# Second copy of the rounded keys by DMA, and first-block low weight parts on GpSimd, in a fused attention and two-MoE-block kernel

**Profile.** One profiled execution on the slowest core, in us unless ns is written; L12 is line 12 of the kernel. 1 busy time (PEld: TensorE's weight loads), 2 busy tenths in 40 slices (PEclk: granted clock), 3 DMA queues, 4 the chain that ended last, 5 costly groups with the idle time before them and its releaser, 6 DMA issues.

```text
span 1009.4 us, 17176 instructions
## 1 busy us (share of the span) xinstructions
PE 991.1 (98%) x6442; PEld 920.4 (91%) x6442; DVE 488.8 (48%) x1204; ACT 417.3 (41%) x1009; POOL 239.2 (24%) x326
## 2 busy tenths in 40 slices
PE   6999999999999999999999999999999999999998
PEld 3666799999999999999999999999999999999997
DVE  6778877667766776646567443112112112112211
ACT  4657666666655665543344542112112112112111
POOL 7655555444444444336000000000000000000000
PEclk9999999999999999999999999999999999999999
DMA  9333311111111220012013200100000000001001
GB/s 331 138 132 103 106 60 65 64 64 64 64 42 61 64 64 27 1 53 74 2 43 105 84 22 1 32 1 8 24 0 16 16 0 24 7 0 31 0 0 31
DMA packets 23817, 51.04 MB, mean 51 GB/s; under 512 B 2124, under 2 KB 11340, under 8 KB 23752
## 3 DMA queue, kind: packets, MB, share of 16 engines
q1 hardware_dynamic: 23752, 50.19, 15.0%
HBM read 45.30 MB, written 4.87 MB: 50 GB/s over the span
## 4 chain that ended last, share of the span: by engine, by line
PE 93%; DVE 3%; ACT 2%; issue 1%; DMA 0%; DVEq 0%; ACTq 0%
PE ps L615 30%; PE ps L548 20%; PE ps L625 15%; PE ps L563 9%; PE ps L527 4%; PE ps L487 4%; PE ps L473 4%; PE ps L513 4%; PE ps L465 2%; PE ps L503 2%; DVE pT L883 1%; DVE xs L920 1%; DVE probs L865 0%; DVE qb L845 0%; ACT probs L666 0%
## 5 line engine op out<-in xcount | busy, mean ns | idle before, releaser
L615 PE MATMUL ps<-xc,wtile 128*128 128x384 f32 x1728 | 311.1, 336 | 0.0
L615 PEld LDWEIGHTS ps<-xc,wtile 128*128 128x128 f32 x1728 | 301.6, 188 | 5.1
L548 PE MATMUL ps<-xs,wtile 128*128 128x256 f32 x1728 | 228.9, 285 | 2.2 <-DVE xs L920 1.4
L548 PEld LDWEIGHTS ps<-xs,wtile 128*128 128x128 f32 x1728 | 214.2, 190 | 4.2 <-issue 1.6
L1042 DVE TENSOR_TENSOR prod_c<-ps,prod_c 128x384 f32<-128x384 f32 x72 | 40.2, 558 | 293.3 <-PE ps L615 293.3
L625 PE MATMUL ps<-wod,uc 128*128 128x512 f32 x648 | 160.7, 393 | 0.0
L625 PEld LDWEIGHTS ps<-wod,uc 128*128 128x128 f32 x648 | 120.5, 188 | 23.6 <-DVE uc L1045 1.3
L393 POOL TENSOR_SCALAR probs<-probs,row_inv 128x128 f32<-128x128 f32 (+2 forms) x144 | 82.3, 584 | 205.6 <-DVE row_inv L875 205.5
L666 ACT ACTIVATE probs<-probs,row_min 128x128 f32<-128x128 f32 (+2 forms) x144 | 84.1, 585 | 86.5 <-DVE row_min L865 85.8
L563 PE MATMUL ps<-us,w 128*128 128x256 f32 x864 | 115.7, 283 | 1.2 <-DVE us L974 1.2
L563 PEld LDWEIGHTS ps<-us,w 128*128 128x128 f32 x864 | 107.7, 189 | 2.6 <-DVE us L974 1.6
(11 more groups left out here) (80 smaller groups left out, 1024.7 us busy)
## 6 DMA issues: line engine op xcount, KB each, us to landing
qk_raw<-qk SPq DMA_DIRECT2D x32, 608.0 KB, 3.8
w_raw<-w_gv SPq DMA_DIRECT2D x12, 512.0 KB, 3.3
v_raw<-v_l SPq DMA_DIRECT2D x16, 320.0 KB, 4.3
out<-act_T SPq DMA_DIRECT2D x18, 256.0 KB, 2.7
w3T<-w3t SPq DMA_DIRECT2D x8, 512.0 KB, 8.4
w_raw<-w SPq DMA_DIRECT2D x8, 512.0 KB, 4.5
wo_raw<-wo SPq DMA_DIRECT2D x12, 256.0 KB, 2.6
wout<-w_out SPq DMA_DIRECT2D x4, 512.0 KB, 6.2
```

Of the source, the lines that this page charges most:

```text
L548: mm = pe.matmul(ps[:, up_bank(n), j * CB:(j + 1) * CB], up_w(t, a, j, kt), xs[:, c % 2, b, kt, :], start=(kt == 0 and x == 0), stop=(kt = ...
L615: mm = pe.matmul(ps[:, slot + j, 0:CC], up_w(t, a, j, kt), xc[:, b, kt, :], start=(kt == 0 and x == 0), stop=(kt == KT - 1 and x == 2))
```

**Old kernel.**

| | before |
|---|---|
| time, median of 3 (range) | 1012.06 us (1011.4 to 1014.33) |
| profiled execution | 1011.94 us, span 1009.4 us |
| TensorE matmul busy | 991.1 us (98%) |
| VectorE busy | 488.8 us (48%) |
| ScalarE busy | 417.3 us (41%) |
| GpSimd busy | 239.2 us (24%) |
| chain that ended last | PE 93%, DVE 3%, ACT 2%, issue 1% |

**Computes.**

```python
# attention: 4 batches x 8 heads, 576 tokens, head size 64
scores = q @ k.T / sqrt(D)
cum = np.cumsum(np.log(np.clip(f, 1e-4, 1.0)), axis=-1)
scores = np.where(causal, -1e9, scores + cum[..., :, None] - cum[..., None, :])
attn = softmax(scores)                     # sum + 1e-9
x = (attn @ v) -> [2304 tokens, 512]
# first block: w1, w2 512x1024, w3 1024x1024, w_out 1024x512
x = ((x @ w1) * (x @ w2)) @ w3 @ w_out
# second block: w_gate, w_val 512x1536, w_out 1536x512
xn = x / sqrt(mean(x * x) + 1e-6) * rms_g
out = (silu(xn @ w_gate) * (xn @ w_val)) @ w_out
```

**Change tried.** For heads from 2 on, GpSimd no longer rounds the keys a second time into `kb`; SyncE issues a DMA that copies `ka[0:64]` to `kb[0:64]`, and TensorE waits for it ahead of the head's first scores. The LO half of `wtile` in the first block is made by GpSimd in place of VectorE, in sixteen halves of 128x512, after GpSimd's other work of slots 11 to 20 and 24 to 29. ScalarE makes the HI part in the same halves, ahead of the slot's exponentials rather than at its end.

```diff
-    W12_SLOT = (13, 15, 17, 19, 21, 25, 27, 29)
+    W12_SLOT = (*range(11, 21), *range(24, 30))
...
+            def copy_k(h):
+                sp.wait_ge(k_hi, h + 1)
+                sp.dma_start(kb[0:64, h % 2, :].bitcast(F32), ka[0:64, h % 2, :].bitcast(F32)).then_inc(kb_in[h % 2], 16)
...
                 if grp == 0 and p >= 1:
                     load_cum(2 * p + 1)
+                    copy_k(2 * p + 1)
...
                 if grp == 3 and p + 1 < PAIRS:
                     load_cum(2 * p + 2)
+                    copy_k(2 * p + 2)
...
                 pool.tensor_copy(ka[:, side, :], raw).then_inc(k_hi, 1)
-                pool.wait_ge(k_hi, 2 * h + 1)
-                pool.tensor_copy(kb[0:64, side, :], raw[0:64, :]).then_inc(k_hi, 1)
-                pool.wait_ge(k_hi, 2 * h + 2)
+                pool.wait_ge(k_hi, h + 1)
+                if h < 2:
+                    pool.tensor_copy(kb[0:64, side, :], raw[0:64, :]).then_inc(k_twice, 1)
+                    pool.wait_ge(k_twice, h + 1)
...
+            def w12_lo_part(i):
+                t, half = i // 2, slice(i % 2 * KT * P, (i % 2 + 1) * KT * P)
+                pool.wait_ge(w12_hi, i + 1)
+                pool.tensor_tensor(wtile[:, t, LO, half], w_raw[t][:, half], wtile[:, t, HI, half].bitcast(F32),
+                                   ALU.subtract).then_inc(w12_lo, 1)
...
                     head_k(2 * p + 3)
+                if s in W12_SLOT:
+                    w12_lo_part(W12_SLOT.index(s))
...
                     pe.wait_ge(cum_in[0], 16 * (p + 2))
+                    if p >= 1:
+                        pe.wait_ge(kb_in[0], 16 * p)
...
                     pe.wait_ge(cum_in[1], 16 * (p + 2))
+                    if p >= 1:
+                        pe.wait_ge(kb_in[1], 16 * p)
...
-                        pe.wait_ge(w12_lo, t + 1)
+                        pe.wait_ge(w12_lo, 2 * t + 2)
...
-            def w12_hi_part(t):
+            def w12_hi_part(i):
+                t, half = i // 2, slice(i % 2 * KT * P, (i % 2 + 1) * KT * P)
                 act.wait_ge(w12_in[t], 16)
-                act.activation(wtile[:, t, HI, :], w_raw[t][:, :], ACT.Copy).then_inc(w12_hi, 1)
+                act.activation(wtile[:, t, HI, half], w_raw[t][:, half], ACT.Copy).then_inc(w12_hi, 1)
...
                     copy_o(s - 3)
+                if s in W12_SLOT:
+                    w12_hi_part(W12_SLOT.index(s))
                 if s < GROUPS:
                     exp(s)
...
-            def w12_lo_part(t):
-                dve.wait_ge(w12_hi, t + 1)
-                dve.tensor_tensor(wtile[:, t, LO, :], w_raw[t][:, :], wtile[:, t, HI, :].bitcast(F32),
-                                  ALU.subtract).then_inc(w12_lo, 1)
```

More of the change, by code:

```diff
@@ L187, in fused_kernel @@
         qa_ready, qb_ready = sem("qa_ready"), sem("qb_ready")
-        k_hi, k_ready = sem("k_hi"), sem("k_ready")
+        k_hi, k_twice, k_ready = sem("k_hi"), sem("k_twice"), sem("k_ready")
+        kb_in = [sem("kb_in_A"), sem("kb_in_B")]
         v_hi, v_ready = sem("v_hi"), sem("v_ready")
@@ L794, in _ @@
                     head_q(2 * p + 2)
-                if s in W12_SLOT:
-                    w12_hi_part(W12_SLOT.index(s))
                 if s == B_SLOT - 1:
@@ L1028, in _ @@
                     head_q_lo(2 * p + 2)
-                if s in W12_SLOT:
-                    w12_lo_part(W12_SLOT.index(s))
                 if s == B_SLOT - 1:
```

**After the run.** The edit saved 0.87% of the run time.

The changed kernel took 1003.77 us (median of 4, 1002.9 to 1004.51) against 1012.16 us (median of 4): ratio 0.9913, 95% interval 0.9896 to 0.9931, so 8.4 us faster, below the range given. In the pair of traced executions it is 1011.94 - 1004.19 = 7.75 us, of which 1009.4 - 1002.4 = 7.0 us lie within the span.

The account below looks back on a forecast made before the run. VectorE, not TensorE, was taken to set the pace from about 78 to 165 us; most of 4.3 us idle TensorE plus a little clock made 4.5 us off 1012.1, giving 1007.6 us, range 1004.5 to 1011.5.

Parts of the forecast that it names:

- the stall at 156 us: TensorE idle for 0.74 us at 156 to 165 us, beside first-block weight splitting; forecast to go nearly whole.
- the clock drop: Behind the idle stretch at 114 us, granted clock 0.94 and 0.72 for two 5 us stretches, worth 1.7 us.
- its rival: GpSimd pieces delay normalisation or stretch VectorE's work, cancelling the saving: not faster, up to 1015 us; 0.33 within 0.3%, 0.07 slower.
- most of the 4.3 us and a little of the clock: Four TensorE idle stretches from 78 to 165 us, plus part of the 1.7 us clock loss: 4.5 us gain.
- the clock term: Gain from the lower granted clock behind 114 to 119 us: worth 1.7 us, only a little counted.
- the stall at 114 us: TensorE idle for 1.50 us at 114 to 119 us; may stay in part, as it also hangs on attention.
- That the copy would come in time: Key copy by DMA, asked for about two slots ahead of the scores needing it, taken as enough.
- GpSimd had room: GpSimd, busy 4.21 of 8 us at 78 to 86, fits each added 1.34 us piece behind a slot's normalisation.
- The earlier rounding: ScalarE rounds the weights in halves, in time in which it waits for row minima; no separate size given.

**Why the prediction was too cautious.**

The direction and the place were right, the size was not: 4.5 us were forecast and 8.4 us measured (1012.16 to 1003.77 us).

**The main cause.** In the kernel before, the low parts of the first-block weights were made on VectorE in whole tiles, 1.2 to 1.7 us each, right ahead of the next slot's row minima, on which TensorE, ScalarE and GpSimd wait. Made by GpSimd in halves, they no longer stand there: from slot 2 to the first block the traces shrink from 86.63 to 82.81 us, 3.8 of the 7.75 us by which the traced pair differs. Another 0.7 us is the stall at 156 us, ahead of which the chain goes through such a subtraction too, and 1.7 us the clock drop behind one of the stalls. Neither moving nor cutting does it alone. With the DMA copy in place, moving whole tiles to GpSimd brought 1.4 us of that, cutting them in halves on VectorE (with the rounding ahead of the exponentials and none in slots 21 to 23) 1.5 us, and halves on GpSimd in those same slots 3.6 us.

**Why the halves count.** The prediction named, as its rival, that GpSimd's pieces could stretch VectorE's work. They do: beside a whole tile of 2.37 us on GpSimd, VectorE's tiny row-sum step took 1.87 us in place of 0.17, and beside a half of 1.27 us it took 1.12 us; each time it ended just after GpSimd did. The Trainium skill (SBUF — State Buffer, Who interferes with whom) says that VectorE and GpSimd share a port pair, and that of two instructions that need it the first to issue has it to its end while the other fully blocks; these rows agree. Behind the whole tile TensorE waited 0.96 us, behind the half not at all: the rival's mechanism is real, its price with halves was nothing. The length is not the whole of it. Whole tiles also stood in slot 21, right ahead of the first block, where beside one of them VectorE's subtractions for that block's input took 4.09 us in place of 1.96 and TensorE waited 1.2 us; the halves leave that slot free. Halves in the old slots were not run, so how much of these 1.2 us is due to the length and how much to the place stays open.

**The step that failed** is the sum, "most of the 4.3 us and a little of the clock", and in it above all the clock term. The prediction had read 1.7 us off the clock drop, but allowed for the stall at 114 us staying in part, and the drop with it, and counted only a little of it. That stall went whole, the granted clock, which fell to 0.50 behind it, does not fall in the changed kernel, and the trace gains all of the 1.7 us. The stalls were sized about right: 4.2 us of idle TensorE went, 1.53 + 0.54 + 1.39 = 3.5 us ahead of the first block and 0.74 us at 156 us. To the first block the gain was 3.8 us, 0.3 more than those stalls, hidden in a stretch that counted TensorE as busy. So 3.8 + 0.7 + 1.7 = 6.2 of the 7.0 us of span have a name, where 4.5 were forecast; the rest, 0.1 us ahead of slot 2 and 0.7 us spread thin behind the first block, was not traced down. A last 0.75 us of the traced pair lies outside the span, on which the prediction put nothing (1011.94 - 1009.4 = 2.54 against 1004.19 - 1002.4 = 1.79 us). It is not chance: outside the span 26 executions of the kernel before spent 2.25 to 2.54 us, ten with the DMA copy alone 2.11 to 2.22, and 30 of the six kernels whose subtractions were moved or cut 1.74 to 1.85. What it consists of no run shows.

**The clock.** The prediction bound the drop to the stall in front of it. That is not enough: the kernel with the DMA copy alone has the same stall of 1.39 us and kept the clock at 1.00, and so did the changed kernel with a stall of 1.48 us put in at that place, which in its trace cost 1.6 us up to the first block and nothing behind it. In the kernel before, 16 of 26 executions showed a mean clock of 0.998, with a median span 2.5 us over that of the others; in 40 executions of the seven other kernels none did. Against those 16 (median 1012.5 us) the changed kernel is 8.7 us faster, against the other ten (median 1010.2 us) 6.4 us, so that about 2.3 us of the gain go with the drop, more than the 1.7 us of the one trace; and even without it the forecast of 4.5 us was too small. What tips it stays open. The Trainium skill (TensorE: Matmul & The Clock Gate, Part 1) says that the clock is set by how busy TensorE has been recently; no run here shows which part of that history counts.

**The key copy by DMA.** The prediction gave it no price. With the copy back on GpSimd the changed kernel took 1004.62 us, 0.85 us more, with ranges that overlap (1004.05 to 1005.78 against 1002.9 to 1004.51 us), and 0.1 us more up to the first block. Alone, the DMA copy made the kernel before 0.2% faster (ratio 0.9979, 0.9969 to 0.9988), 0.26 us of it up to the first block. Most of this goes with the clock drop: none of its ten executions has a mean clock of 0.998, and against the executions of the kernel before that don't have it either (median 1010.2 us), its 1009.30 us are 0.9 us less. Why the drop is gone while the stall is as long as before is not shown. That the copy would come in time held: it landed 2.3 us after issue, and TensorE's waits show none for it.

**What held besides.** GpSimd had room: a half took 1.43 us on average (1.34 forecast), and the subtractions fit even with the key copy kept. From 165 to 455 us TensorE is fully busy before and after. The earlier rounding, for which ScalarE's waiting time was counted on, is free but also worth nothing: with the halves on GpSimd and the rounding back at the slot's end, slot 2 to the first block took 82.77 us.

**What to carry to other kernels.**

Work that has slack should not stand in a queue ahead of work that others wait for: find the engine whose queue the chain goes through, and move or cut what stands in front. When it moves to an engine whose instructions can hold up the first one's, as GpSimd's held up VectorE's here, cut it small, since even the shortest step waited a long one out, and keep it out of the slots in which the first engine has no slack. And when stalls go, count what follows them too, a clock drop in particular; its chance is to be read from several executions, not from one trace.

**What the runs showed of the hardware that was not expected.**

The first 20 us can decide a comparison at 0.2%. In two of the eight traces, those of the kernel with ScalarE's rounding put back at the slot's end and of the one with the stall put in, four matmuls of slot 0 took 3.34 and 3.33 us, where they took 1.72 to 1.82 us in the other six, with the granted-clock column at 1.00 in all; they also began 0.9 to 1.0 us later than in the changed kernel, and slot 2 came 2.2 to 2.3 us later. Neither kernel differs from the changed one there, and the six spans of the first of them fall into two groups 1.3 to 2.5 us apart. Why is open. Counting from slot 2 to the first block leaves this out: the three kernels with halves on GpSimd and no stall took 82.77, 82.81 and 82.94 us, while their median times lie 1.5 us apart.
